# Query tiles of a fused attention and two-layer kernel regrouped from 3, 3, 3, 3 to 2, 3, 3, 4

**Profile.** The page is one execution under the profiler, slowest core; times in us unless marked ns, Lnnn a source line. Parts: engine busy times, 40 slices in busy tenths (PEclk is TensorE's granted clock), DMA queues, the critical chain, the costliest instruction groups (busy, mean ns, idle before and its releaser), DMA issues.

```text
span 631.3 us, 10366 instructions
## 1 busy us (share of the span) xinstructions
PE 622.7 (99%) x3706; PEld 586.1 (93%) x3706; DVE 444.9 (70%) x703; ACT 376.1 (60%) x853; POOL 358.1 (57%) x441
## 2 busy tenths in 40 slices
PE   8999999999999999999999999999999999999996
PEld 7889999999999999999999999998999999999995
DVE  5655756354655656443577789989999799988995
ACT  4754766366444545443222577777877777778774
POOL 6899866122333334330222469887777677767773
PEclk9999999999999999999999999999999999999999
DMA  7786311052021402000443210021001100001001
GB/s 253 233 256 232 109 43 43 1 164 84 1 85 44 142 12 73 19 2 0 134 134 117 89 63 2 0 101 51 1 1 72 57 24 0 1 2 50 1 0 56
DMA packets 28972, 43.36 MB, mean 69 GB/s; under 512 B 4080, under 2 KB 19440, under 8 KB 28400
## 3 DMA queue, kind: packets, MB, share of 16 engines
q1 hardware_dynamic: 28912, 42.61, 20.5%
HBM read 36.31 MB, written 6.29 MB: 67 GB/s over the span
## 4 chain that ended last, share of the span: by engine, by line
PE 97%; ACT 1%; issue 1%; POOL 0%; DVE 0%; ACTq 0%; POOLq 0%; DVEq 0%
PE h_ps L1551 27%; PE y_ps L1874 21%; PE y_ps L1563 21%; PE s_ps L1551 11%; PE o_ps L1551 5%; PE o_ps L1681 3%; PE s_ps L1608 2%; PE s_ps L1630 2%; PE s_ps L1604 1%; PE y_ps L1604 1%; PE o_ps L1691 1%; PE y_ps L1651 1%; PE h_ps L1542 1%; PE o_ps L1651 1%; PE y_ps L1630 0%
## 5 line engine op out<-in xcount | busy, mean ns | idle before, releaser
L1551 PE MATMUL h_ps<-xT,weights 128*128 128x384 f32 x960 | 190.2, 340 | 0.4 <-DVE sq L1246 0.3
L1551 PEld LDWEIGHTS h_ps<-xT,weights 128*128 128x128 f32 x960 | 167.4, 188 | 3.7 <-issue 2.5
L1563 PE MATMUL y_ps<-hid,weights 128*128 128x384 f32 x768 | 149.7, 338 | 0.0
L1874 PE MATMUL y_ps<-weights,hid 128*128 128x512 f32 x576 | 141.8, 392 | 0.0
L1563 PEld LDWEIGHTS y_ps<-hid,weights 128*128 128x128 f32 x768 | 132.8, 188 | 0.5 <-issue 0.5
L1874 PEld LDWEIGHTS y_ps<-weights,hid 128*128 128x128 f32 x576 | 107.1, 188 | 19.3 <-POOL hid L789 0.3
L880 ACT ACTIVATE sq<-sq 128x384 f32<-128x384 f32 x64 | 33.4, 522 | 105.1 <-DVE sq L1246 105.1
L789 POOL TENSOR_TENSOR hid<-p_buf,hid 128x384 fp32r<-128x384 f32 x63 | 64.1, 1018 | 46.9 <-ACT hid L1109 46.8
L1207 DVE TENSOR_TENSOR hid<-sq,hid 128x384 fp32r<-128x384 f32 x64 | 47.2, 738 | 60.1 <-ACT hid L839 60.1
L1236 DVE RECIPROCAL s_ps<-q_buf 128x384 f32<-128x384 f32 x32 | 81.9, 2560 | 3.3
L780 POOL TENSOR_TENSOR q_buf<-h_abs,q_buf 128x384 f32<-128x384 f32 x64 | 65.7, 1026 | 17.9 <-ACT q_buf L856 14.6
(11 more groups left out here) (148 smaller groups left out, 875.9 us busy)
## 6 DMA issues: line engine op xcount, KB each, us to landing
weights_raw<-in_w_pack SPq DMA_DIRECT2D x32, 512.0 KB, 3.9
bk_raw<-in_k_pack SPq DMA_DIRECT2D x24, 256.0 KB, 3.6
q_pair<-in_q_pack SPq DMA_DIRECT2D x21, 256.0 KB, 3.5
bv<-in_v_pack SPq DMA_DIRECT2D x24, 128.0 KB, 2.1
y_scratch<-xT SPq DMA_DIRECT2D x2, 1536.0 KB, 6.1
xT<-y_scratch SPq DMA_DIRECT2D x2, 1536.0 KB, 6.7
out_y<-out_stage SPq DMA_DIRECT2D x3, 768.0 KB, 3.6
inv_cols<-in_q_pack SPq DMA_DIRECT2D x3, 256.0 KB, 4.5
```

What stands on the lines that cost most here:

```text
L1551: ins = nc.tensor.matmul(by_tile(bank), weights[:, i, wp, W_IN, t * P:(t + 1) * P], x_part(parity, xp, t), start=(t == 0 and n == 0), stop ...
L1563: ins = nc.tensor.matmul(y_ps[:, m, 0:NT], weights[:, i, wp, W_OUT, m * P:(m + 1) * P], hid[:, i % 2, gp, :], start=(i == 0 and n == 0), s ...
L1874: ins = nc.tensor.matmul(y_bank(turn, t), hid2[:, i % RING, gp, t * P:(t + 1) * P], weights[:, i, wp, W_OUT, :], start=(i == 0 and n == 0) ...
```

**Old kernel.**

| | before |
|---|---|
| median time, us (lowest to highest) | 632.15 (632.06 to 632.57) |
| profiled execution: its own time / its span, us | 633.04 / 631.3 |
| TensorE busy (matmuls) | 622.7 us, 99% |
| TensorE weight loads | 586.1 us, 93% |
| VectorE, ScalarE, GpSimd busy | 444.9, 376.1, 358.1 us |
| mean granted TensorE clock | 0.998 of full speed |
| chain that ended last | TensorE 97% |

**Reference program.**

```
q, k, v: (2, 8, 768, 64)          # batch, heads, sequence, head size
scores = q @ k^T / 8              # kept where key < n_sink or 0 <= query - key < window
a      = softmax(scores); x = a @ v          -> (1536, 512)
y      = relu(x @ w_in)**2 @ w_out            # 512 -> 2048 -> 512
h      = y @ w2_in                            # 512 -> 2048
g      = (a0 + a1 h + a2 h^2 + a3 h^3) / (1 + |b0||h| + |b1| h^2 + 1e-6)
out    = g @ w2_out                           # 2048 -> 512
```

**Change tried.** The first layer's blocks take two, three, three and four tiles: their matmuls have 256, 384, 384 and 512 moving columns. The lead goes from 30 units to 22, and plain float32 scores are used for 24 units instead of 32. The pairs left over are laid out as 10, 14, 14 in the first three blocks (before: 10, 12, 12). GpSimd no longer splits groups of queries and keys for their own use; it splits only the keys of the fifth and sixth groups, which later units read as the tile before. ScalarE and VectorE split all groups from the seventh on. `xT` gets a seventh tile slot, the weights' loads are put behind other groups' loads, and ScalarE's share of the weight splits starts three steps later in block 0. In the second layer the tiles come in the order 5-7, 9-11, (0, 1, 8), 2-4.

```diff
+    TILES_OF = (2, 3, 3, 4)
+    START = (0, 2, 5, 8, 12)
+    SLOT_OF = (0, QT, 0, QT)
+    SLOTS = 2 * QT + 1
+    LEAD_TILES = TILES_OF[0]
+    WIDEST = TILES_OF[-1] * P
...
-    LEAD = 30
-    EARLY = 8
+    LEAD = 22
+    EARLY = 6
+    THIRD_QUERIES = 5
+    LAST_PAIRS = (11, 21, 35, 49)
...
+        hid_wide = sb("hid_wide", [P, 2, 2, WIDEST], F32R)
+        sq_wide = sb("sq_wide", [P, 2, WIDEST], F32)
...
-                half = e + (e // 5 if blk else min(e, 1) + e // 6)
+                half = e + (min(e, 1) + e // 6, e // 28 + (2 if e > 8 else 0), 0)[blk]
...
+        def split_at(k):
+
+            return {EARLY: 2 * EARLY - 1, EARLY + 1: 2 * EARLY}.get(k, 2 * k - 3)
...
+            WEIGHTS_BEHIND = {4: (2,), 5: (3,), 6: (4,), 7: (5, 6), 8: (7, 8, 9), 9: (10, 11), 10: (12, 13), 11: (14, 15)}
...
             def banded():
-                for i in range(5):
+                for i in range(3):
                     weight_high(0, i)
                     weight_low(i, w_high, i + 1)
                 pool.wait_ge(ks_loaded, 16)
-                for split in (split_earlier, split_kq):
-                    for k in (EARLY, EARLY + 1):
-                        split(k)
-                for i in range(5, EARLY_W):
+                for k in (EARLY, EARLY + 1):
+                    split_earlier(k)
+                for i in range(3, EARLY_W):
                     weight_high(0, i)
                     weight_low(i, w_high, i + 1)
...
-                    if kind == "B" and n % 2 and EARLY + 2 <= n // 2 + 2 < GROUPS:
-                        split_high(n // 2 + 2)
+                    if kind == "B" and split_group(n):
+                        split_high(split_group(n))
...
-                        if blk == 0 and 2 <= i < FT - EARLY_W + 2:
-                            weight_high(i + EARLY_W - 2)
+                        if blk == 0 and 5 <= i < FT - EARLY_W + 5:
+                            weight_high(i + EARLY_W - 5)
...
-                        ins = nc.tensor.matmul(y_ps[:, m, 0:NT], weights[:, i, wp, W_OUT, m * P:(m + 1) * P],
-                                               hid[:, i % 2, gp, :], start=(i == 0 and n == 0),
+                        ins = nc.tensor.matmul(y_ps[:, m, 0:of.shape[-1]], weights[:, i, wp, W_OUT, m * P:(m + 1) * P],
+                                               of[:, i % 2, gp, :], start=(i == 0 and n == 0),
...
-                    if 3 <= s < UNITS + 3:
+                    if 3 <= s < H * LEAD_TILES + 3:
                         weigh(s - 3)
...
-                        pe.wait_ge(tile_ready, QT * (blk + 1))
-                    first(i, blk % 2, h_ps[:, 0:NT], mm1_done, amid)
+                        pe.wait_ge(tile_ready, START[blk + 1])
+                    first(i, slots_of(blk), h_ps[:, 0:wide(blk)], mm1_done, amid)
```

More of the change, by code:

```diff
@@ L59, in build @@
     assert DM == 2 * GROUP * D and 2 * D == P and KC == PAIRS and QT == 3 and BLOCKS == 4 and H == 2 * GROUP
-    assert LEAD == UNITS + 6 and EARLY % 3 == 2 and LEAD <= GROUP * EARLY and FT == 16 and SINK_CAP * H == P
+    assert LEAD == H * LEAD_TILES + 6 and THIRD_QUERIES % 3 == 2 and LEAD <= GROUP * EARLY and GROUP * EARLY <= JOINED and FT == 16 and SINK_CAP * H == P
+    assert sum(TILES_OF) == TILES and LAST_PAIRS[0] == LEAD // 2 and LAST_PAIRS[-1] == P_ALL + 1
     y_scratch = nc.dram_tensor("y_scratch", (BLOCKS, P, QT, 2, KC, P), F32, kind="Internal").ap()
     v_t = v_rows.rearrange("b (t p) m -> b p t m", p=P)
-    out_v = out.rearrange("(n t p) m -> n p t m", t=QT, p=P)
-    ctx, raw_mem, band, general = ExitStack(), ExitStack(), ExitStack(), ExitStack()
+    out_v = out.rearrange("(t p) m -> p t m", p=P)
+    ctx, raw_mem, x_mem, band, general = ExitStack(), ExitStack(), ExitStack(), ExitStack(), ExitStack()
     with ctx:
@@ L99, in build @@
         sq = sb("sq", [P, 2, NT], F32)
+        xT = sb("xT", [P, SLOTS, 2, KC, P], F32R, x_mem)
+        x_mem.close()
+        sb("xT_first", [P, SLOTS - 1, 2, KC, P], F32R)
         q_pair = sb("q_pair", [P, 2, GROUP * P], F32, band)
@@ L121, in build @@
         band.close()
+        sb("xT_last", [P, 2, KC, P], F32R)
         k_raw = sb("k_raw", [P, 2, S], F32, general)
@@ L264, in queries @@
         def queries(k):
-            return inv_cols[:, :] if k % 3 == 2 and k <= EARLY else q_pair[:, q_slot(k), :]
+            return inv_cols[:, :] if k % 3 == 2 and k <= THIRD_QUERIES else q_pair[:, q_slot(k), :]
         def q_slot(k):
-            return k % 3 if k <= EARLY else (k - EARLY - 1) % 2
+            return k % 3 if k <= THIRD_QUERIES else (k - THIRD_QUERIES - 1) % 2
         def wait_queries(eng, k):
-            before = k // 3 if k <= EARLY else 3 + (k - EARLY - 1) // 2
+            past = THIRD_QUERIES + 1
+            before = k // 3 if k < past else past // 3 + (k - past) // 2
             eng.wait_ge(q_loaded[q_slot(k)], 16 * (before + 1))
@@ L277, in o_bank, with block_of, slot_of, slots_of @@
         def o_bank(qt):
-            return y_ps[:, 3, :] if qt in (0, 2) else o_ps[:, :]
+            return y_ps[:, 3, :] if qt == 1 else o_ps[:, :]
+        def block_of(qt):
+            return max(blk for blk in range(BLOCKS) if START[blk] <= qt)
+        def slot_of(qt):
+            return SLOT_OF[block_of(qt)] + qt - START[block_of(qt)]
+        def slots_of(blk):
+            return slice(SLOT_OF[blk], SLOT_OF[blk] + TILES_OF[blk])
+        def at_once(qt):
+            return qt + 1 in START or qt == DIVIDED - 1
+        def wide(blk):
+            return TILES_OF[blk] * P
+        def hid_of(blk):
+            return (hid_wide if TILES_OF[blk] > QT else hid)[:, :, :, 0:wide(blk)]
+        def sq_of(blk):
+            return (sq_wide if TILES_OF[blk] > QT else sq)[:, :, 0:wide(blk)]
         def slots_before(qt):
@@ L284, in done_at @@
         def done_at(s):
-            return [qt for qt in range(QT) if slots_before(qt) == s]
+            return [qt for qt in range(LEAD_TILES) if slots_before(qt) == s]
         def steps(blk):
-            first = PAIRS * QT * (blk + 1) + 1 if blk else LEAD // 2
+            first, last = LAST_PAIRS[blk], LAST_PAIRS[blk + 1]
             found = [("B", first)]
-            for p in range(first + 1, PAIRS * QT * (blk + 2) + 2):
+            for p in range(first + 1, last + 1):
                 found.append(("A", p))
-                if p < PAIRS * QT * (blk + 2) + 1:
+                if p < last:
                     found.append(("B", p))
@@ L417, in build, with split_group, two_paths @@
         last_ready = sem("last_ready")
-        def two_paths(eng, banded, full, rest=lambda: None):
+        def split_at(k):
+            return {EARLY: 2 * EARLY - 1, EARLY + 1: 2 * EARLY}.get(k, 2 * k - 3)
+        def split_group(n):
+            found = [k for k in range(EARLY, GROUPS) if split_at(k) == n]
+            return found[0] if found else None
+        def two_paths(eng, banded, full, rest):
             eng.wait_ge(path_ready, 1)
@@ L425, in two_paths, with x_part, whole, turn_slots @@
                 banded()
-                rest()
+                rest(True)
             with eng.Else():
                 full()
-                rest()
+                rest(False)
         def flat(ap):
             return ap.rearrange("p o n -> p (o n)")
-        def x_part(parity, part, c):
-            slots = slice(QT * parity, QT * parity + QT) if isinstance(parity, int) else bass.ds(parity * QT, QT)
+        def x_part(slots, part, c):
             return xT[:, slots, part, c, :]
+        def whole(slots):
+            return xT[:, slots, :, :, :].rearrange("p j c t n -> p j (c t n)").bitcast(F32)
+        def turn_slots(turn, banded):
+            first = (0, QT + 1, 1, QT + 1)[turn] if banded else QT * (turn % 2)
+            return slice(first, first + QT)
+        def turn_tiles(turn, banded):
+            if banded:
+                return ((5, 6, 7), (9, 10, 11), (0, 1, 8), (2, 3, 4))[turn]
+            return tuple(QT * ((turn + 2) % BLOCKS) + t for t in range(QT))
         def by_tile(ap):
@@ L459, in load_k @@
                     sp.wait_ge(kq_ready, k - EARLY - 1)
+                    if k < EARLY + 4:
+                        sp.wait_ge(bk_low, 2 * (k - EARLY - 1))
                 elif 4 <= k:
@@ L464, in load_q @@
             def load_q(k):
-                if EARLY + 3 <= k:
+                if EARLY + 2 <= k:
                     sp.wait_ge(kq_ready, k - EARLY - 1)
+                elif THIRD_QUERIES + 3 <= k:
+                    sp.wait_ge(u_scored, GROUP * (k - 1))
                 elif 3 <= k:
@@ L486, in store_y @@
                 sp.wait_ge(y_out, KC * (blk + 2))
[L487 to L490, removed]
+                sp.dma_start(y_scratch[blk, :, 0:TILES_OF[blk]].rearrange("p j c t n -> p j (c t n)"),
+                             whole(slots_of(blk))).then_inc(y_stored, 16)
             load_k(0)
@@ L508, in banded @@
                 load_sinks(0)
-                for k in range(4, EARLY + 2):
```

(133 more changed lines are left out.)

75 lines of the change are left out of this document (35 added, 40 removed).

**Outcome.** Change in run time: +3.2%.

The changed kernel takes 652.25 us (median, 650.79 to 653.39) beside 632.12 us for the kernel before: a ratio of 1.0316, 95% interval 1.0288 to 1.0343, 20 us slower. The profiled execution took 653.36 us with a span of 651.6 us. Two of the four executions took about 651 us and two about 653.4 us, and the profiled one is of the second kind. Its steps of the second layer take 4.21 us instead of 4.17, which makes the stage from block 3 to the end 2.9 us longer than in the kernel before.

What follows compares the result with a forecast made beforehand. TensorE was taken to bound the kernel, busy 622.7 of 631.3 us; with regrouping free and the second layer unchanged, 632.15 - 3.0 (units moved) + 1.0 (stalls) = 630.1 us, range 626.8 to 634.0.

Steps and rivals of the forecast that it cites:

- a trade of equal amounts: First layer's regrouping: first block's 384 matmuls save 21 us, last block's 384 cost 21 us, so it should cost nothing.
- Matmul time in proportion to the width: TensorE's layer matmuls: 174 ns at 384 columns, 229 ns at 512, so 256 columns take 119 ns.
- The price of the last block's width: Last block of the first layer: its 384 matmuls, widened from 384 to 512 columns, cost 21 us.
- New waits in block 0: First block: step shrinks from about 5.1 to 3.8 us, early splits and weights needed faster; 1 us of stalls.
- Eight units moved out of the lead: Units moved between the layer's matmuls take about 0.74 us of TensorE instead of 1.12: 8 x 0.38 = 3.0 us less.
- The strongest other side: First block: weight load holds 256-column matmuls at 134 ns instead of 119, losing 5.8 us, about 636 us; slower overall 0.24.

**Why the prediction was wrong.**

The forecast was 630.1 us, in a range of 626.8 to 634.0, and faster; the kernel took 652.25 us. The main cause is that block 0, the first layer's first block, which takes two tiles instead of three, was no longer set by TensorE once its layer matmuls were a third shorter and it began 10 us earlier. The matmuls cost 23.2 us less (384 x (174 - 113.5) ns) and the block became 3.6 us shorter, 88.82 to 85.22 us, while the wider matmuls of the last block cost the full 23 us more. The regrouping was to be a trade of equal amounts, and one side of it was not paid.

- *Matmul time in proportion to the width: right.* 256, 384 and 512 columns take 113, 174 and 233 ns. The Trainium skill, "TensorE: Matmul & The Clock Gate", section "Back-to-back issue gap", gives for a single matmul at full clock the columns over 2.4 GHz and some 2.5 ns, which would be an estimate of 109, 163 and 216 ns; by the trace the part over the columns is 6, 14 and 20 ns, and the trace decides. The price of the last block's width, forecast at 21 us, was 23.0: 22.2 in its own stage and 0.8 for fourteen of its matmuls that start before it.

- *New waits in block 0, taken as 1 us: this step failed.* They cost 19.6 us. TensorE was idle for 12.1 us instead of 0.7, 11.4 us more, and busy for 8.2 us more than the shorter matmuls leave, of which some 5 us (an estimate from the mean clock) were lost to the clock and 3 are not attributed. The forecast saw that the block's step would shrink, from 5.1 to 3.8 us by its count (by the trace 88.82 / 16 = 5.6 us, of which 4.1 would have been left), and it named the early splits and the weights; but it put a price only on GpSimd's sum of work, and not on the order in which things become ready. The last weight tile of the block was ready at 105.5 us in both kernels, though the block began at 29.1 us instead of 39.2. That the earlier start and the narrower matmuls ask for everything sooner is shown; how the loss divides between the two is not. VectorE and ScalarE had 48.3 us to do in a block of 85.2 and were still in the way: each step's work passes from TensorE to VectorE to ScalarE and back, with attention, splits and loads in between in fixed order. In the chain that ended last TensorE's own weighing at 46.8 us frees the buffer for a load at 47.7 us; from there the chain leads by way of a second such load (58.2 us) and the splits on ScalarE and GpSimd to a weight tile, for which TensorE waits until 67.9 us.

- *No single wait is the cause.* Leaving out 14.5 us of TensorE's work in block 0 won 4.7 us, with 18.9 us of idle TensorE instead of 12.1: the block is mostly paced by the others. With the weights loaded and begun earlier, their wait fell from 6.2 to 0.8 us and 5.6 us were won; with the later splits of the block made tiny on top of that, 4.3 us more, to 642.38 us. Letting TensorE go without the late weights, everything else unchanged, won only 2.2 us, since waits for probabilities and normalization took over. The move of the splits to ScalarE and VectorE, in blocks of three tiles and with the long lead, cost 3.1 us; giving the first two groups back to GpSimd in the narrow block cost 4.7 us, as the weights came later. What remains of block 0 after the best of these, 76.59 us beside 65.6 us (88.82 - 23.2), has 6.5 us of idle TensorE in it and was not taken apart further.

- *The lower clock comes with the waits, and the forecast priced a wait as its idle time alone.* After the wait of 1.79 us at 66 us, twelve matmuls took 201 ns each instead of 113, and the granted clock was 0.66 over the stretch from 67 to 72 us, a mix of 2.4 and 1.2 GHz; from 63 to 66 us it was 1.00. The Trainium skill, the same page, section "HAM oscillation — how this bites in real kernels", tells of matmul bursts that lose the fast clock to waits between them; the trace agrees, with 0.94 over block 0 beside 1.00 before.

- *Eight units moved out of the lead, 3.0 us won: right in size, and that was luck.* The forecast had a unit (one tile, one head) at 1.12 us in the lead and 0.74 between the matmuls. In the lead the eight saved 10.04 us, 1.26 us each, probably as a unit has its share of bringing a tile out. Between the matmuls they cost 0.87 us each: blocks 1 and 2 grew by 8.81 us, of which 1.0 was new idle time and 0.8 the last block's wider matmuls, so that 7.0 us remain for eight. Both ends of the difference were too low by some 0.13 us.

- *The strongest other side, a weight load that holds the narrow matmul at 134 ns, for 636 us: not seen.* At full clock the narrow matmul took 113 to 115 ns. The block lost its time in waits and at the lower clock behind them.

The sum of the stages is then -10.0 + 7.0 for the units, -23.2 + 23.0 for the widths, +19.6 in block 0, +1.0 for new idle time in blocks 1 and 2, and +2.9 for the second layer, of which some 2 us belong to the profiled execution and not to the change: +20.3 us, the difference of the spans.

**What to carry to other kernels.**

Where a stage is 99% TensorE, ask how much shorter it may get before the next chain sets it: put the other engines' work in its order, with the loads' queue and its waits, beside the shorter step; low busy shares don't answer this. A trade that shortens one stage and lengthens another is even only if the shortened one is still bound by what was taken away. A wait on TensorE can cost more than its length: behind the three longest waits of block 0, of 1.79, 2.79 and 3.04 us, the matmuls ran at the lower clock.

**What was not expected of the hardware.**

Waits of 1.79, 2.79 and 3.04 us were each followed by matmuls at about half the rate: the granted clock was 0.66 from 67 to 72 us, 0.58 from 37 to 41 us, right behind the wait of 2.79, and 0.72 from 84 to 90 us, around the end of the wait of 3.04. Behind a wait of 1.49 us it stayed at 1.00 (98 to 101.9 us). And the matmul's time over its columns grows with them, 6 ns at 256 and 20 ns at 512 columns, so that a wide block gains nothing per column: 0.443, 0.453 and 0.455 ns for each column at 256, 384 and 512.
